# Expert rows kept in token order and gathered per tile through a slot-to-token table

**Profile.** How to read it: one execution, slowest core, us unless ns; L and a number is a source line. 1 busy time by engine, 2 the same in 40 slices (tenths; PEclk the granted TensorE clock), 3 DMA queues, 4 the chain that set the end, 5 groups by cost and what they waited for, 6 DMA issues and landing times.

```text
span 580.5 us, 9323 instructions
## 1 busy us (share of the span) xinstructions
PE 541.1 (93%) x2990; PEld 454.7 (78%) x2991; DVE 333.8 (58%) x612; ACT 259.4 (45%) x548; POOL 168.6 (29%) x178
## 2 busy tenths in 40 slices
PE   8899999987879999999999999946899999999997
PEld 7777888862868888787778778846888988988986
DVE  3588767844762225573973961275437837837782
ACT  3556676521041226373765832365435434434420
POOL 5074005100360002240432420066515315315300
PEclk9899999989679999999999999967899999999999
DMA  9999698910138214755694848143000100100101
GB/s 156 316 262 248 145 235 251 355 37 0 71 148 305 94 36 133 246 180 200 248 321 159 302 159 267 57 123 106 0 1 1 54 0 0 54 0 0 55 2 54
DMA packets 76067, 78.06 MB, mean 134 GB/s; under 512 B 51248, under 2 KB 51264, under 8 KB 76032
## 3 DMA queue, kind: packets, MB, share of 16 engines
q1 hardware_dynamic: 65664, 54.01, 31.6%
q10 hardware_dynamic: 6960, 12.85, 6.9%
q0 software_dynamic: 3408, 10.77, 5.3%
HBM read 58.48 MB, written 19.14 MB: 134 GB/s over the span
## 4 chain that ended last, share of the span: by engine, by line
PE 69%; DVE 8%; issue 6%; ACT 5%; POOL 5%; DMA 2%; SPq 2%; DVEq 1%; ACTq 0%; POOLq 0%
PE bank_a L1451 7%; PE bank_a L1453 7%; PE bank_a L1452 7%; PE bank_c L1451 5%; PE bank_c L1453 5%; PE bank_c L1452 5%; PE bank_b L1452 4%; PE bank_b L1451 4%; PE bank_b L1453 4%; PE bank_b L1324 4%; PE bank_c L1338 3%; DVE w_lo L1143 3%; ACT w_hi L767 3%; PE bank_c L1337 2%; POOL x_tok L638 2%
## 5 line engine op out<-in xcount | busy, mean ns | idle before, releaser
L1143 DVE TENSOR_TENSOR w_lo<-mix_w,w_hi 128x1024 fp32r<-128x1024 f32 x44 | 67.4, 1576 | 3.1 <-ACT w_hi L767 3.1
L767 ACT ACTIVATE w_hi<-mix_w 128x1024 fp32r<-128x1024 f32 x56 | 55.9, 1056 | 24.5 <-DVEq L1136 15.7
L699 ACT ACTIVATE region<-region,neg_max 128x256 f32<-128x256 f32 (+1 forms) x96 | 46.3, 483 | 36.6 <-DVE neg_max L945 36.6
L1451 PE MATMUL bank_a<-w_hi,xe_hi 128*128 128x512 f32 x128 | 52.9, 413 | 4.2 <-DVE xe_lo L1147 4.2
L1451 PE MATMUL bank_c<-w_hi,hid_hi 128*128 128x512 f32 x128 | 53.1, 415 | 0.0
L1451 PE MATMUL bank_a<-x_hi,mix_w_hi 128*128 128x384 f32 x128 | 45.7, 357 | 6.6 <-POOL x_lo L646 4.6
L1453 PE MATMUL bank_a<-w_hi,xe_lo 128*128 128x512 f32 x128 | 51.3, 401 | 0.0
L1452 PE MATMUL bank_a<-w_lo,xe_hi 128*128 128x512 f32 x128 | 51.2, 400 | 0.0
L1453 PE MATMUL bank_c<-w_hi,hid_lo 128*128 128x512 f32 x128 | 50.4, 394 | 0.0
L1452 PE MATMUL bank_c<-w_lo,hid_hi 128*128 128x512 f32 x128 | 50.3, 393 | 0.0
L1158 DVE TENSOR_TENSOR hid_lo<-bank_b,hid_hi 128x512 fp32r<-128x512 f32 x32 | 22.1, 691 | 44.5 <-ACT hid_hi L807 25.3
(11 more groups left out here) (241 smaller groups left out, 1301.7 us busy)
## 6 DMA issues: line engine op xcount, KB each, us to landing
mix_w<-in_moe_w SPq DMA_DIRECT2D x64, 512.0 KB, 5.7
x_sorted<-zeros ACTq DMA_DIRECT2D x4, 1536.0 KB, 6.8
region<-x_sorted ACTq DMA_DIRECT2D x17, 256.0 KB, 3.5
y_sorted<-region POOLq DMA_DIRECT2D x16, 256.0 KB, 2.8
region<-in_q SPq DMA_DIRECT2D x16, 192.0 KB, 5.0
region<-in_k SPq DMA_DIRECT2D x16, 192.0 KB, 5.2
region<-in_v SPq DMA_DIRECT2D x16, 192.0 KB, 4.2
out<-region SPq DMA_DIRECT2D x12, 256.0 KB, 2.0
```

Source lines behind the costliest of these rows:

```text
L699: nc.scalar.activation(src, src, ACT.Exp, bias=neg_max[:, c:c + 1], scale=-1.0, accum_out=row_sum[:, c:c + 1]).then_inc(probs_ready, 1)
L767: nc.scalar.activation(w_hi[s][:, piece(n)], raw[:, piece(n)], ACT.Copy).then_inc(w_hi_split, 1)
L1143: tt(w_lo[s][:, piece(n)], raw[:, piece(n)], w_hi[s][:, piece(n)], ALU.subtract).then_inc(w_split[n], 1)
L1451: mm(out, lhs[0], rhs[0], start=first, stop=False)
```

**Timings so far.**

| what | value |
|---|---|
| time, median of 3 | 579.47 us |
| the profiled execution's own time | 582.1 us |
| its span in the trace | 580.5 us |
| PE busy | 541.1 us, 93% of the span |
| DVE, ACT, POOL busy | 333.8, 259.4, 168.6 us |
| mean granted TensorE clock | 0.962 of full |
| attention, routing, expert tiles | to about 121, 169 and 375 us of the span |

**Reference program.**

```python
def _moe_ref(x, w_gate, w_local, w1, w2):
    logits = np.einsum('bsd,de->bse', x, w_gate)
    local_gate = 1.0 / (1.0 + np.exp(-np.einsum('bsd,de->bse', x, w_local).squeeze(-1)))
    ...
            fresh_e = int(np.argmax(logits[b, s]))
            if s == 0 or local_gate[b, s] < 0.5:
                e = fresh_e
            else:
                e = prev_e if prev_e >= 0 else fresh_e
            prev_e = e
            ...
            h = np.maximum(x[b, s] @ w1[e], 0.0)
            out[b, s] = p[e] * (h @ w2[e])
```

**Patch.** The sorted copy of the rows and its zero fill go. POOL stores the rows to `x_rows` in token order, four stores as the blocks of attention end, behind one row of zeros. DVE splits each slot's number into tile and place, and PE multiplies 0/1 matrices of the places by the token numbers into a table `map_i` that gives for each tile and place a token's row, or row 0. POOL gathers each tile's rows into `x_in` by that table, the first tile's too. In the loop the gather for tile t + 1 stands at the start of POOL's part of tile t, behind POOL's store of the output of tile t - 1, where ACT loaded it before in the middle of tile t - 1. The core of the diff (declarations and the dropped zero fill of `x_sorted` are left out):

```diff
@@ -61,8 +61,7 @@
             return ctx.enter_context(nc.semaphore(name))
 
 
-        X_TILES = -(-(STEPS + 2) // HP) * HP
-        x_sorted = nc.dram_tensor("x_sorted", (X_TILES * P, D), F32, kind="Internal").ap()
+        x_rows = nc.dram_tensor("x_rows", (1 + NT * P, D), F32, kind="Internal").ap()
         y_sorted = nc.dram_tensor("y_sorted", (STEPS * P, D), F32, kind="Internal").ap()
 
 
...
@@ -371,7 +377,7 @@
                     with engine.Fori(start, end) as t:
                         list_tile(t)
 
-        FIRST_SPLIT = 5
+        FIRST_SPLIT = 2
         POOL_PIECES = (1, 5)
 
         def unit(c):
...
@@ -575,7 +584,12 @@
                 nc.gpsimd.tensor_tensor(out=w_lo[0][:, piece(n)], in0=raw[:, piece(n)], in1=w_hi[0][:, piece(n)], op=ALU.subtract).then_inc(w_split[n], 1)
 
 
-            pool.wait_ge(block_done, HP * BLOCKS)
+            for kb in range(BLOCKS):
+                pool.wait_ge(block_done, (HP - 1) * BLOCKS + kb + 1)
+                pool.dma_start(x_rows[1 + kb * CT:1 + (kb + 1) * CT, :].rearrange("(i p) d -> p i d", p=P),
+                               x_tok[:, kb * CH:(kb + 1) * CH, :]).then_inc(x_stored, 16)
+            nc.gpsimd.iota(tok_row, base=1, pattern=[[P, NT]], channel_multiplier=1,
+                           allow_small_or_imprecise_dtypes=True).then_inc(iotas_done, 1)
             nc.gpsimd.iota(e_iota, base=0, pattern=[[1, E]], channel_multiplier=0,
                            allow_small_or_imprecise_dtypes=True).then_inc(iotas_done, 1)
             nc.gpsimd.iota(t_iota, base=0, pattern=[[1, STEPS + 1]], channel_multiplier=0,
...
@@ -584,29 +598,36 @@
                            allow_small_or_imprecise_dtypes=True).then_inc(iotas_done, 1)
             nc.gpsimd.memset(first_tok, 0.0).then_inc(iotas_done, 1)
             nc.gpsimd.memset(r_go_on, 1.0).then_inc(iotas_done, 1)
-            pool.wait_ge(iotas_done, 17)
+            pool.wait_ge(iotas_done, 18)
             nc.gpsimd.memset(r_go_on[:, :, 0:1], 0.0).then_inc(iotas_done, 1)
             for j in range(0, NT, QT):
                 last = nc.gpsimd.memset(first_tok[0:1, j:j + 1], 1.0)
             last.then_inc(iotas_done, 1)
 
 
-            pool.wait_ge(zero_filled, HP * 32)
-            pool.wait_ge(slots_set, 1)
-            for j in range(NT):
-                pool.indirect_dma_start(out=x_sorted, out_offset=bass.IndirectOffsetOnAxis(ap=slot_i[:, j:j + 1].bitcast(U32), axis=0),
-                                        in_=x_tok[:, j, :], in_offset=None).then_inc(scattered[j // TAKEN], 16)
-            pool.wait_ge(scattered[0], 16 * TAKEN)
-            pool.wait_ge(scattered[1], 16 * (NT - TAKEN))
-
-
-            pool.sem_inc(rows_sorted, 1)
+            pool.wait_ge(x_stored, 16 * (BLOCKS + 1))
+            pool.wait_ge(map_set, 1)
+            pool.indirect_dma_start(out=x_in, out_offset=None, in_=x_rows,
+                                    in_offset=bass.IndirectOffsetOnAxis(ap=map_i[:, 0:1].bitcast(U32), axis=0)).then_inc(x_in_got, 16)
+
+
+            pool.wait_ge(zero_filled, HP * 16)
             pool.dma_start(y_sorted[(STEPS - 1) * P:STEPS * P, :], zeros[:, :]).then_inc(y_stored, 16)
             pool.wait_ge(steps_set, 1)
             def list_tile(t):
                 mode = pool.value_load(step_mode[0:1, bass.ds(t, 1)], min_val=0, max_val=3)
 
+                def next_x():
+
+                    pool.wait_ge(xin_turned, t + 1)
+                    nc.gpsimd.tensor_copy(row_now[:, :], map_i[:, bass.ds(t + 1, 1)]).then_inc(row_set, 1)
+                    pool.wait_ge(row_set, t + 1)
+                    pool.sem_inc(row_ready, 1)
+                    pool.indirect_dma_start(out=x_in, out_offset=None, in_=x_rows,
+                                            in_offset=bass.IndirectOffsetOnAxis(ap=row_now[:, 0:1].bitcast(U32), axis=0)).then_inc(x_in_got, 16)
+
                 def tile(s):
+                    next_x()
                     pool.wait_ge(y_stored, t * 16 + 16)
                     pool.sem_inc(y_free, 1)
                     if s is not None:
...
@@ -766,23 +779,15 @@
                     act.wait_ge(w_in[n], loaded)
                     nc.scalar.activation(w_hi[s][:, piece(n)], raw[:, piece(n)], ACT.Copy).then_inc(w_hi_split, 1)
 
-            def load_x(t):
-                act.dma_start(x_in, x_sorted[bass.ds(t * P, P), :]).then_inc(x_in_got, 16)
-
             def set_x_hi(t):
                 act.wait_ge(xin_turned, t + 1)
                 nc.scalar.activation(xe_hi[:, :], bank_t[:, 0, :], ACT.Copy).then_inc(x_hi_set, 1)
-                load_x(t + 1)
 
             act.wait_ge(routing_done, 1)
             split_hi(1, range(FIRST_SPLIT), 32)
 
-            act.wait_ge(xin_turned, 1)
-            act.wait_ge(scattered[0], 16 * TAKEN)
-            nc.scalar.activation(xe_hi[:, :], bank_t[:, 0, :], ACT.Copy).then_inc(x_hi_set, 1)
+            set_x_hi(0)
             split_hi(1, range(FIRST_SPLIT, PIECES), 32)
-            act.wait_ge(rows_sorted, 1)
-            load_x(1)
             def list_tile(t):
                 mode = act.value_load(step_mode[0:1, bass.ds(t, 1)], min_val=0, max_val=3)
 
...
@@ -1111,15 +1116,26 @@
             link(tt(r_tmp, r_tmp, r_hot, ALU.mult))
             link(nc.vector.reduce_sum(slot_f, r_tmp, AX_X))
             link(nc.vector.tensor_copy(slot_i[:, :], slot_f))
-            nc.vector.sem_inc(slots_set, 1)
-
+            ahead(ts(slot_parts[:, 0, :], slot_i[:, :], P - 1, None, ALU.bitwise_and))
+            link(ts(slot_parts[:, 1, :], slot_i[:, :], 7, None, ALU.arith_shift_right))
+            link(nc.vector.tensor_copy(slot_at, slot_parts[:, :, :]))
+
+            place, tile_of = slot_at[:, 0, :], slot_at[:, 1, :]
+
+            def per_tile(a):
+                return a.rearrange("p (j o) -> p j o", o=1).to_broadcast([P, NT, STEPS + 1])
+
+            link(tt(spread, t_iota.rearrange("p (o t) -> p o t", o=1).to_broadcast([P, NT, STEPS + 1]), per_tile(tile_of), ALU.is_equal))
+            link(tt(spread, spread, per_tile(tok_row), ALU.mult))
             for j in range(NT):
-                ts(pick[:, j, :], slot_iota, slot_f[:, j:j + 1], None, ALU.is_equal).then_inc(picks_set, 1)
+                ts(pick[:, j, :], slot_iota, place[:, j:j + 1], None, ALU.is_equal).then_inc(picks_set, 1)
 
             link(nc.vector.tensor_copy(end_i[:, :], r_cum))
             link(tt(r_step, t_iota.rearrange("p (t o) -> p t o", o=1).to_broadcast([P, STEPS + 1, E]),
                     r_cum.rearrange("p (o e) -> p o e", o=1).to_broadcast([P, STEPS + 1, E]), ALU.is_ge))
             link(nc.vector.reduce_sum(r_stepe, r_step, AX_X))
+            dve.wait_ge(map_done, 1)
+            nc.vector.tensor_copy(map_i[:, :], map_bank).then_inc(map_set, 1)
             link(nc.vector.tensor_copy(step_e[:, :], r_stepe[:, 0:STEPS]))
             link(ts(step_mode[:, :], r_stepe[:, 0:STEPS], 1.0, None, ALU.add))
             link(ts(step_mode[:, :], step_mode[:, :], 1, None, ALU.bitwise_and))
...
@@ -1441,7 +1457,7 @@
 
 
             def turn_tile(t):
-                pe.wait_ge(x_in_got, 16 * t)
+                pe.wait_ge(x_in_got, 16 * t + 16)
                 for d in range(DK):
                     last = nc.tensor.transpose(bank_t[:, 0, d * P:(d + 1) * P], x_in[:, d * P:(d + 1) * P], ident[:, :])
                 last.then_inc(xin_turned, 1)
...
@@ -1452,14 +1468,15 @@
                 mm(out, lhs[0], rhs[1], start=False, stop=False)
                 return mm(out, lhs[1], rhs[0], start=False, stop=last)
 
-            warm_up(bank_t[:, 1, :], 3)
-
-            for d in range(DK):
-                for j in range(NT):
-                    if d == 0:
-                        pe.wait_ge(picks_set, j + 1)
-                    last = mm(bank_t[:, 0, d * P:(d + 1) * P], x_tok[:, j, d * P:(d + 1) * P], pick[:, j, :], start=j == 0, stop=j == NT - 1)
-            last.then_inc(xin_turned, 1)
+            warm_up(bank_t[:, 1, :], 2)
+
+            for j in range(NT):
+                pe.wait_ge(picks_set, j + 1)
+                last = mm(map_bank, pick[:, j, :], spread[:, j, :], start=j == 0, stop=j == NT - 1)
+            last.then_inc(map_done, 1)
+            for n in range(12):
+                mm(bank_t[:, 1, 0:P], ones[:, :], earlier[:, :], start=True, stop=True)
+            turn_tile(0)
             pe.wait_ge(steps_set, 1)
             def list_tile(t):
                 slot = pe.value_load(step_slot[0:1, bass.ds(t, 1)], min_val=0, max_val=2)
```

More of the change, by code:

```diff
@@ L175, in attention_moe_mix @@
         slot_f = part(NT)
+        slot_at = part(2, NT)
+        tok_row = part(NT)
+        spread = part(NT, STEPS + 1)
         pick = mix_w[:, SLOT_W:SLOT_W + NT * P].rearrange("p (j t) -> p j t", j=NT)
@@ L180, in attention_moe_mix @@
         slot_i = sb("slot_i", [P, NT], I32)
+        slot_parts = sb("slot_parts", [P, 2, NT], I32)
+        map_i = sb("map_i", [P, STEPS + 1], I32)
+        row_now = sb("row_now", [P, 1], I32)
         tiles_i = sb("tiles_i", [P, E], I32)
```

(25 more changed lines are left out.)

**Forecast.** The prediction took the wait between routing and first expert tile, then PE, to set the time. It summed 579.5 - 5 (shorter start) + 20 (PE's waits in the tiles) to about 595 us, range 578 to 608 us.

**Effect.** Change in run time: +10.7%.

The changed kernel takes 642.01 us (median of 4 runs, 640.02 to 644.33) beside 580.21 us of the kernel before on the same chip, a ratio of 1.1065 with a 95% interval of 1.1019 to 1.111. The span of the profiled run grows from 580.5 to 640.6 us. All of the growth lies in the list of expert tiles: from ACT's first copy of an output to its last it is 184.37 to 374.71 us before (190.3 us) and 182.12 to 434.97 us after (252.85 us). What comes before is 2.3 us shorter, and what follows the last copy is as long as it was (205.8 and 205.6 us).

A forecast was written before the change was run, and what follows sets the result against it.

The forecast's parts named there:

- That the request comes too late, and that PE waits for it in each tile: Expert tiles: POOL requests rows only after its last output store, 4.0 us before PE's turn; 5.6 us needed.
- the forecast of 1.6 us: Each expert tile: PE waits some 1.6 us for the gathered rows, 5.6 us needed where 4.0 us are left.
- 2.5 in the sum: POOL, output store to gather start: loop turn 1.33 us, table column copy 0.3 us, indirect transfer start 0.9 us.
- Over about 15 tiles ... this adds about 20 us: Expert list: PE's wait of some 1.6 us repeats in each tile, nothing makes it up; about 20 us added.
- The 3.1 us from issue to landing: Gather in each expert tile: its rows land 3.1 us after issue, one part of the 5.6 us needed.
- The lower clock was put at nothing: PE in the expert list: the prediction has no term for a lower clock behind waits.
- 4 to 5 us gained: Routing to first expert tile: first matmul starts near 165 us instead of 169.24 us, 4 to 5 us gained.

**Why the direction was right and the size was not.**

The main cause of the measured outcome: POOL asks for a tile's rows only after it has stored the output of the tile two before. In a plain tile, one without weight loads, its gather starts 2.2 us before PE could use the rows (185.78 to 187.99 us), where the kernel before asked for them 10.4 us ahead (179.83 to 190.24 us). The load before, and PE's turn of the gathered rows after, with its wait:

```profile
179.83 0.38 ACTq L770 DMA_DIRECT2D region<-x_sorted  x1
```

```profile
189.25 0.66 PE L1462 MATMUL bank_t<-ident,region 128*128 128x128 f32 x4 [1.26 <-DMA region<-x_rows,row_now]
```

PE then waits in every tile, 42.0 us in all, and after the longer waits it runs at the lower clock, which adds 22.8 us. With the same gather asked for as soon as the buffer is free, and all else as in the changed kernel, the time was 578.76 us, that of the kernel before (ratio 0.9972, 0.994 to 1.0004), and the clock in the list was 1.00.

- **That the request comes too late, and that PE waits for it in each tile: right.** In the four tiles without weight loads the forecast of 1.6 us nearly met the measured waits of 1.12 to 1.81 us. Two errors partly cancelled there: from the end of the store to the start of the gather POOL needed 1.77 us for 2.5 in the sum, and the rows landed 3.4 us after that for 3.1.
- **"Over about 15 tiles ... this adds about 20 us": the first step that failed.** It took the wait of a plain tile for all 15. The 3.1 us from issue to landing came from the scatters of the routing, when no weights were being loaded. In the list the landing took 4.9 us at the median and 7.4 us at most, and PE waited 2.46 to 5.43 us in eleven tiles. In those tiles the transfer engines also carry weights, of the next expert or of the next layer (a DMA share of 0.41 to 0.66 where it was 0.11 to 0.13 in plain tiles). The trace shows the two together; a run without the weight loads was not made. In some tiles POOL's own part stretched as well: while DVE split weights, a gather's issue took up to 1.78 us for 1.00, and the copy of a table column up to 1.09 us for 0.18. The Trainium skill, "SBUF — State Buffer", section "SBUF: two separate sides", says that VectorE and GpSimd share a pair of ports under an exclusive lock, and that a VectorE instruction with two SBUF inputs holds it for its whole length against a GpSimd instruction that reads SBUF. The longest copy agrees with it: it ended at 244.24 us, and VectorE's run of four such instructions at 244.20 us. Whether the longer issues have the same cause, no run here shows.
- **The lower clock was put at nothing: the second step that failed.** Behind waits of 2.46 us and more the granted clock of a tile fell to between 0.82 and 0.91, behind waits up to 1.81 us it stayed at 1.00. The same matmuls took 210.5 us for 187.7 us, 22.8 us more. That this is a cost of its own was shown by 12 matmuls that nobody needs, put before each wait: the clock was 1.00 throughout, and the kernel took 633.97 us for 642.01 us although it did 40 us of useless work.
- **"4 to 5 us gained" at the start: also wrong, but small.** From the slots' being ready to the first expert matmul it took 14.8 us for 16.7, so 1.9 us were gained; the part of the routing ahead of that was 1.5 us longer in this profile, for which no run gives the cause. In place of the 96 matmuls that had picked the first tile's rows, PE had 24 small ones and ran the routing's end at half clock (0.51 granted from 153.5 to 164 us, where it had been 1.00 from 154.2 to 165.1 us): the table's 12 matmuls took 5.2 us and their warming followers 5.3 us, and the first gather landed 3.9 us after its issue. The attention ended 2.3 us earlier than before (118.9 for 121.2 us), but at 122.0 us in the kernel with the early gather, whose attention is the same, so that gain is not shown to be the change's. With the gather asked for early, the whole change is worth 0 to 0.6%.
- **Place or kind of transfer.** With the old plain loads put at the late place, and nothing else changed, the kernel took 614.41 us, 34 us more than before. The late place thus does about half of the loss even with a plain load (in the list 28.2 of 62.6 us), and the gather's later start and landing go with the rest. Neither matters when the request is early: the early gathers landed after up to 6.9 us and nobody waited in the list.

POOL's plain stores of 256 KB landed 2.4 us after their issue at the median, its gathers of the same size 3.4 us at best and 4.9 us at the median. The Trainium skill, "DMA: Bandwidth & Descriptors", section "Anatomy of one DMA — SWDGE (gpsimd) path", fits about 2.0 us and the bytes over 436 GB/s to a transfer issued by GpSimd, which gives an estimate of 2.6 us here; the plain stores agree with it, the gathers do not.

**What to carry to other kernels.**

A transfer into a single buffer should be asked for where the buffer is freed, not where the issuing engine next comes round: in an engine that works in order, every wait ahead of the request (here for the last output) becomes part of the transfer's time. Take the landing time for such a sum from the stretch where the transfer will run, with its traffic, and from its longest and not only its median. And where PE has no slack, look at the clock behind a wait as well as at the wait: here it added more than half as much again.

**What was not expected of the hardware.**

With 96 matmuls fewer at the routing's end PE had 0.51 of its clock there for 1.00, and the table's 12 small matmuls took 0.43 us each. Before, 24 warming matmuls at half clock ran straight into the 96; after, 16 of them were followed by 2.4 us of idle time. Which of these differences did it was not tried. In the list, waits of 2.5 us already went with a mean granted clock of 0.90 of their tile, waits of 1.8 us with 1.00; behind 12 matmuls that nobody needs, a wait of 2.7 us went with 1.00 too.

The granted clock and busy time of PE at the routing's end, before:

```profile
154.20:165.10 10.90, 10.85 (x97) 1.00 0.45 171
```

and after:

```profile
153.50:164.00 10.50, 10.47 (x50) 0.51 0.17 52
```
